# Last pair's numerators kept in other memory, its second head between two products, and new orders in the first steps of the up and down stage

## The diff under test

The last pair's numerators go straight into their place in `xT` and are normalised there, its denominators go to a part of `x_sum`, and its reciprocals stand at the ends of steps 4 and 5. Waits for the last pair become waits for the pairs that a block reads. On TensorE its second head's numerators move from between steps 0 and 1 to between the seventh and fourth product of step 1. ScalarE's and VectorE's orders in steps 1 and 2 are rewritten.

```diff
--- before.py
+++ after.py
@@ -239,6 +239,7 @@
         block = ctx.enter_context(nc.Block())
 
         w_bd = x_sum[:, 0, 0, 0:3 * feat]
+        last_den = x_sum[:, T3 - T2, :, :].rearrange("p k t -> p (k t)")[:, 0:seq]
         xT_v = xT[:, :].rearrange("p (k t) -> p k t", k=k_tiles)
         qT_ps = qn_ps[:, 0:2 * BANK]
         num_ps = (qn_ps[:, 2 * BANK:4 * BANK], qT_ps)
@@ -255,6 +256,14 @@
 
         def halves(rows):
             return rows.rearrange("p (a n) -> p a n", a=2)
+
+        def heads_of(p):
+
+            return bass.ds((p % k_tiles) * n_tok + (p // k_tiles) * seq, seq)
+
+        def pairs_of(x):
+
+            return -(-(x + 1) * block_cols // seq) * k_tiles
 
         def rows_of(h):
             return slice(h * head_dim, (h + 1) * head_dim)
@@ -426,7 +435,7 @@
 
             def first_x_sums():
 
-                pool.wait_ge(xT_ok, 2 * k_tiles)
+                pool.wait_ge(xT_ok, pairs_of(0))
                 add = nc.gpsimd.tensor_tensor
                 add(operand(0, T1), x_half(0, 0, 1), x_half(0, 0, 0), ALU.subtract).then_inc(x_sum_pool, 1)
                 add(operand(0, T3), x_half(0, 1, 1), x_half(0, 0, 1), ALU.subtract).then_inc(x_sum_pool, 1)
@@ -538,13 +547,22 @@
                 nc.scalar.activation(halves(den[rows, :]), nums(h)[rows_of(1 - h), :, :], ACT.Copy,
                                      bias=DEN_EPS).then_inc(den_ok, 1)
 
+            def keep_last_num(h):
+
+                act.wait_ge(num_ok, 2 * last_pair + h + 1)
+                rows = rows_of(h)
+                nc.scalar.activation(halves(xT[rows, heads_of(last_pair)]), nums(h)[rows, :, :], ACT.Copy
+                                     ).then_inc(den_ok, 1)
+                nc.scalar.activation(halves(last_den[rows, :]), nums(h)[rows_of(1 - h), :, :], ACT.Copy,
+                                     bias=DEN_EPS).then_inc(den_ok, 1)
+
             def xo_split(x, k):
 
                 if x >= n_blocks:
                     act.wait_ge(out_act, 2 * (x - n_blocks + 1))
                     act.wait_ge(out_dve, 2 * (x - n_blocks + 1))
                 else:
-                    act.wait_ge(xT_ok, k_tiles * 2 if x == 0 else n_pairs)
+                    act.wait_ge(xT_ok, pairs_of(x))
                 if k in (T2, T1, T3, T4):
                     if x == 0:
                         act.wait_ge(x_sum_pool, 4)
@@ -578,7 +596,7 @@
                 if st.fresh(q - RING):
                     act.wait_ge(d_spilled[q % RING], 16 * st.spills(q - RING))
                 if q == RING - 1:
-                    act.wait_ge(xT_ok, n_pairs)
+                    act.wait_ge(xT_ok, last_pair)
                 nc.scalar.activation(d_ring[:, q % RING, 0, :, :], d_raw[:, :, :], ACT.Copy).then_inc(d_hi_ok, 1)
 
             def gate(q):
@@ -672,14 +690,14 @@
             tap(0, 2)
             q_features(last_pair, 1)
             d_split(0)
-            keep_num(last_pair, 0)
+            keep_last_num(0)
             keep_c21(0)
-            keep_num(last_pair, 1)
             tap(1, 0)
             gate(0)
             tap(1, 1)
             tap(1, 2)
             g_split(0)
+            keep_last_num(1)
             keep_c21(1)
             w_split(3, 0)
             act.wait_ge(pads_ok, 1)
@@ -691,14 +709,18 @@
                 gate(q - 1)
                 if real:
                     tap(q, 0)
+                if q == 2:
+                    tap(q, 1)
+                    g_split(q - 1)
                 if st.fresh(q + 1):
                     w_split(q + 1, 1)
                 if change:
                     xo_split(x + 1, B11)
-                g_split(q - 1)
+                if q > 2:
+                    g_split(q - 1)
                 if real and i == 0:
                     xo_split(x, B22)
-                if real:
+                if real and q > 2:
                     tap(q, 1)
                 if st.fresh(q - 1):
                     d_split(q - 1)
@@ -788,8 +810,19 @@
             def normalise(p):
 
                 dve.wait_ge(rden_ok, 2 * (p + 1))
-                at = (p % k_tiles) * n_tok + (p // k_tiles) * seq
-                nc.vector.tensor_tensor(xT[:, bass.ds(at, seq)], num[:, :], den[:, :], ALU.mult).then_inc(xT_ok, 1)
+                nc.vector.tensor_tensor(xT[:, heads_of(p)], num[:, :], den[:, :], ALU.mult).then_inc(xT_ok, 1)
+
+            def invert_last(half):
+
+                dve.wait_ge(den_ok, 4 * n_pairs)
+                some = slice(half * n_half, (half + 1) * n_half)
+                nc.vector.reciprocal(last_den[:, some], last_den[:, some]).then_inc(rden_ok, 1)
+
+            def normalise_last():
+
+                dve.wait_ge(rden_ok, 2 * n_pairs)
+                rows = xT[:, heads_of(last_pair)]
+                nc.vector.tensor_tensor(rows, rows, last_den, ALU.mult).then_inc(xT_ok, 1)
 
             def keep_kv(p):
                 dve.wait_ge(kv_ok, 2 * (p + 1))
@@ -822,7 +855,7 @@
                     dve.wait_ge(out_act, 2 * (x - n_blocks + 1))
                     dve.wait_ge(out_dve, 2 * (x - n_blocks + 1))
                 else:
-                    dve.wait_ge(xT_ok, n_pairs)
+                    dve.wait_ge(xT_ok, pairs_of(x))
                 if x > 1:
                     dve.wait_ge(xo_lo_dve, st.low(x - 1, T4))
                 else:
@@ -946,29 +979,32 @@
             keep_c12(1)
             g_low(0)
             clip(1)
+            keep_c11(2)
+            activate(1)
+            w_low(3, 0)
             w_sums(3)
-            w_low(3, 0)
-            for q in range(2, st.total + 1):
+            g_low(1)
+            w_low(3, 1)
+            keep_c22(2)
+            d_low(1)
+            w_sums(4)
+            w_low(4, 0)
+            keep_c12(2)
+            clip(2)
+            for q in range(3, st.total + 1):
                 x, i = divmod(q, ff_pairs)
                 real = q < st.total
                 change = real and i == ff_pairs - 1 and x + 1 < LAYERS * n_blocks
-                if q == 2:
-                    keep_c11(q)
                 activate(q - 1)
-                if real and q > 2:
+                if real:
                     keep_c11(q)
                 g_low(q - 1)
                 if real and i == 0 and x > 0:
                     xo_low(x, B22)
                 if st.fresh(q + 1):
                     w_low(q + 1, 1)
-                if q == 3:
-                    invert(last_pair, 1)
-                    normalise(last_pair)
                 if st.fresh(q - 1):
                     d_low(q - 1)
-                if q == 2:
-                    invert(last_pair, 0)
                 if change:
                     xo_low(x + 1, B11)
                 if st.fresh(q + 2):
@@ -989,6 +1025,10 @@
                     keep_c12(q)
                 if q < st.per_layer:
                     clip(q)
+                if q in (4, 5):
+                    invert_last(q - 4)
+                if q == 5:
+                    normalise_last()
                 if change:
                     xo_low(x + 1, T3)
                     xo_low(x + 1, T4)
@@ -1228,12 +1268,12 @@
             numerators(last_pair, 0)
             up_fourth(0)
             up_third(0)
-            numerators(last_pair, 1)
             up_first(1)
             up_second(1)
             up_sixth(1)
             up_fifth(1)
             up_seventh(1)
+            numerators(last_pair, 1)
             up_fourth(1)
             up_third(1)
 
```

## What the kernel has to compute

```python
def phi(x):                                   # x: 576 x 64 per head, w_phi: 64 x 128
    proj = x @ w_phi
    proj = proj - max(abs(proj), axis=-1)
    return concat([exp(proj), exp(-proj)], -1)
kv  = phi(k).T @ v
num = phi(q) @ kv
den = phi(q) @ sum(phi(k), rows) + 1e-6
x = num / den                                 # heads side by side: 2304 x 512
h = x @ moe_w_in;  x = where(h > 0, h, exp(min(h, 0)) - 1) @ moe_w_out      # 512 -> 2048 -> 512
h = x @ moe2_w_in; x = (h * clip(h + 3, 0, 6) / 6) @ moe2_w_out
```

## Where the time went without the edit

| | us |
|---|---|
| time, median of 3 runs | 971.03 (969.93 to 971.04) |
| time of the profiled execution | 970.02 |
| its span in the profile | 968.1 |
| TensorE busy | 955.3 (99%) |
| VectorE busy | 561.5 (58%) |
| ScalarE busy | 453.3 (47%) |
| TensorE in the chain that ended last | 95% |

### One profiled run, no edit

How to read it: one execution, slowest core, us unless ns; L and a number is a source line. 1 busy time by engine, 2 the same in 40 slices (tenths; PEclk the granted TensorE clock), 3 DMA queues, 4 the chain that set the end, 5 groups by cost and what they waited for, 6 DMA issues and landing times.

```text
span 968.1 us, 14656 instructions
## 1 busy us (share of the span) xinstructions
PE 955.3 (99%) x5798; PEld 893.8 (92%) x5798; DVE 561.5 (58%) x580; ACT 453.3 (47%) x617; POOL 91.9 (9%) x68
## 2 busy tenths in 40 slices
PE   9999999998899999999999999999999999999998
PEld 9999999997799999999999999999999999999997
DVE  5888889857675653536434486667534344433332
ACT  5666688764444542335323264544543234333332
POOL 2222387610000000000000000000000000000000
PEclk9999999999999999999999999999999999999999
DMA  5222222473467683545445236575876453655411
GB/s 174 81 81 81 79 74 78 149 286 141 185 234 270 231 330 133 226 156 203 183 176 212 114 141 233 223 293 203 320 283 263 161 224 135 239 199 226 163 45 65
DMA packets 45603, 176.57 MB, mean 182 GB/s; under 512 B 23408, under 2 KB 23536, under 8 KB 33264
## 3 DMA queue, kind: packets, MB, share of 16 engines
q1 hardware_dynamic: 45408, 175.65, 48.9%
q10 hardware_dynamic: 144, 0.20, 0.1%
HBM read 124.98 MB, written 50.86 MB: 182 GB/s over the span
## 4 chain that ended last, share of the span: by engine, by line
PE 95%; DVE 3%; ACT 1%; issue 0%; ACTq 0%; POOL 0%; DVEq 0%; POOLq 0%
PE out_ps L1160 39%; PE up_ps L1133 35%; PE qn_ps L1102 6%; PE kv_ps L1075 5%; PE proj_ps L1010 5%; PE qn_ps L1091 2%; PE kv_ps L1078 1%; DVE g_lo L883 1%; PE qn_ps L1212 0%; PE kv_ps L1059 0%; DVE w_ring L858 0%; DVE den L786 0%; DVE t_up L875 0%; ACT g_hi L600 0%; DVE d_ring L868 0%
## 5 line engine op out<-in xcount | busy, mean ns | idle before, releaser
L1160 PE MATMUL out_ps<-g_hi,d_ring 128*128 128x512 f32 (+1 forms) x1536 | 378.3, 336 | 0.2 <-DVE g_lo L883 0.2
L1133 PE MATMUL up_ps<-xo_hi,w_ring 128*128 128x384 f32 x1344 | 360.2, 336 | 6.8 <-DVE h_up L905 4.8
L1160 PEld LDWEIGHTS out_ps<-g_hi,d_ring 128*128 128x128 f32 x1536 | 268.5, 189 | 30.4 <-DVE g_lo L883 0.6
L1160 PE MATMUL out_ps<-g_lo,d_ring 128*128 128x512 f32 (+1 forms) x768 | 257.9, 336 | 0.0
L1133 PEld LDWEIGHTS up_ps<-xo_hi,w_ring 128*128 128x128 f32 x1344 | 246.1, 189 | 8.9 <-issue 8.7
L1133 PE MATMUL up_ps<-xo_lo,w_ring 128*128 128x384 f32 x672 | 225.7, 336 | 0.0
L1160 PEld LDWEIGHTS out_ps<-g_lo,d_ring 128*128 128x128 f32 x768 | 145.4, 189 | 15.3
L1133 PEld LDWEIGHTS up_ps<-xo_lo,w_ring 128*128 128x128 f32 x672 | 126.7, 189 | 0.1
L607 ACT ACTIVATE taps<-up_ps 128x384 f32<-128x384 f32 x144 | 69.9, 485 | 117.3 <-PE up_ps L1133 117.2
L910 DVE TENSOR_TENSOR h_up<-taps,up_ps 128x384 f32<-128x384 f32 x48 | 26.6, 554 | 166.5 <-PE up_ps L1133 166.5
L883 DVE TENSOR_TENSOR g_lo<-t_up,g_hi 128x1536 fp32r<-128x1536 f32 x48 | 84.4, 1758 | 52.5 <-ACT g_hi L600 52.5
(11 more groups left out here) (95 smaller groups left out, 939.7 us busy)
## 6 DMA issues: line engine op xcount, KB each, us to landing
w_ring<-up_split SPq DMA_DIRECT2D x32, 1792.0 KB, 7.6
d_ring<-down_split SPq DMA_DIRECT2D x32, 1024.0 KB, 9.3
up_split<-w_ring SPq DMA_DIRECT2D x16, 1792.0 KB, 6.7
down_split<-d_ring SPq DMA_DIRECT2D x16, 1024.0 KB, 8.8
qk_raw<-qk SPq DMA_DIRECT2D x32, 320.0 KB, 2.9
w_raw<-w_up SPq DMA_DIRECT2D x16, 512.0 KB, 8.7
d_raw<-w_down SPq DMA_DIRECT2D x16, 512.0 KB, 6.8
v_ones<-v SPq DMA_DIRECT2D x16, 320.0 KB, 3.6
```

Source lines behind the costliest of these rows:

```text
L1133: last = nc.tensor.matmul(up_ps[:, bank, 0:HALF], w_ring[:, q % RING, s, cols], o[:, b, k, :], start=(first and m == 0), stop=(m == 5), sk ...
L1160: last = nc.tensor.matmul(out_ps[:, at:at + piece.stop - piece.start], d_ring[:, q % RING, s, r, cols], g[:, q % 2, r, piece], start=(i == ...
```

## A guess before measuring

The prediction took TensorE to bound the kernel, with gains only in its waits in steps 1 to 3 and the slow clock: 971.0 - 8.5 + 1.1 = 963.6 us, range 961.8 to 967.0 us.

## On the chip

The edit saved 0.96% of the run time.

The changed kernel takes 961.19 us (median of 4, 960.99 to 961.47), the kernel before 970.56 us (median of 4) on the same chip: 0.9904 of it, 95% interval 0.9893 to 0.9916.

A forecast was written before the change was run, and what follows sets the result against it.

The forecast's parts named there:

- What bounds the kernel, and where the time can be won: TensorE, busy nearly throughout, sets the end; only its waits in steps 1 to 3 can be won, 8.5 us with slow clock.
- a pool of 6.8 + 1.7 us: TensorE, steps 1 to 3: 4.8 us waiting for VectorE's sums, 2.0 us for ScalarE's taps, 1.7 us of slow clock.
- the three waits for ScalarE's taps: TensorE's waits of 2.0 us in all, to go by step 2's earlier tap, the unheld split and the moved numerators.
- step 2's gain: VectorE in step 2 loses a reciprocal of 1.95 us and its sum moves forward, against a TensorE wait of 1.8 us.
- the new costs of 1.1 us: VectorE idles about 2 us before step 2's first sum; step 2's last and step 3's second sum may come late, estimated 1.1 us.
- the five of the forecast: TensorE's waits in steps 1 to 3: two for VectorE's second sum, three for ScalarE's taps, 6.8 us in all.
- The reciprocals' new place, put at nothing: VectorE in steps 4 and 5: the moved reciprocals should fit its slack, with no cost counted.
- The start: The time of the kernel before from which the forecast subtracts: 971.0 us.
- The other side: Reciprocals in steps 4 and 5 make VectorE's later sums late, with slow clock after each wait: 972.9 us; chance of slower 0.03.

## Afterwards

### Why the prediction was right in its direction and too small in its size

**What bounds the kernel, and where the time can be won: right.** The forecast was that the change can win only TensorE's waits in steps 1 to 3 and the slow clock behind the longest of them, a pool of 6.8 + 1.7 us. After the change the trace lists no wait in these steps, and the granted clock is 1.00 throughout them. The span fell by 8.6 us.

**The main cause: the last pair's two reciprocals and its product stood on VectorE, in steps 2 and 3, ahead of sums that TensorE needed.** With only these three put back into steps 2 and 3, the changed kernel went from 961.2 to 966.2 us, and waits of 1.8 and 2.5 us returned, with a stretch of 4.8 us at a granted clock of 0.64, for 18 matmuls that take 3.1 us at 1.00. These are the two levels of 2.4 and 1.2 GHz, with the stretch partly at each. Of the 9.4 us this part is the largest. In steps 4 and 5 the same instructions cost next to nothing: no wait of TensorE is listed from there to the end.

**The other parts.** The forecast gave the three waits for ScalarE's taps to three causes, and each came back when its cause was put back. Holding ScalarE's weight split for the last pair, on top of the early reciprocals, gave 968.3 us, 2.1 us more, and a tap's wait of 0.5 us. The old orders of ScalarE and VectorE in step 2 alone cost 1.0 us (962.15 us), with a tap's wait of 0.8 us as the only one in steps 1 to 3. The second head's numerators back between steps 0 and 1 alone cost 1.0 us (962.15 us), with a tap's wait of 0.7 us. The forecast gave step 2's gain to the removed reciprocal and also to the sum moved forward; the second was not needed, since with the old order and the reciprocals in steps 4 and 5 the wait for that sum stayed away.

**The step that failed: the new costs of 1.1 us.** The forecast took VectorE's 2 us of idling ahead of step 2's first sum, with the weight sums behind it, to make two later sums, step 2's last and step 3's second, late by 1.1 us together. The idling is there (2.05 us), and both sums come at the moment at which TensorE wants them (they end at 236.33 and 249.96 us), but the lateness is not worth more than 0.35 us: in the changed kernel two matmuls take 0.76 us at 236.13, where pairs beside them take 0.51, and two take 0.61 at 249.90:

```profile
235.61 0.51 PE L1173 MATMUL up_ps<-xo_hi,w_ring 128*128 128x384 f32 x2
...
236.13 0.76 PE L1173 MATMUL up_ps<-xo_hi,w_ring 128*128 128x384 f32 x2
...
249.90 0.61 PE L1173 MATMUL up_ps<-xo_hi,w_ring 128*128 128x384 f32 x2
```

The forecast does not say how the 1.1 us was made up, so why it was too high stays open. One thing would make a sum of durations too high. VectorE's ten instructions from 229.04 us to the end of step 2's last sum at 236.33 have durations that add to 7.91 us, in 7.29 us of time: most begin some 0.08 us before the record of the one ahead ends. The Trainium skill, VectorE: DVE Perf Modes, section "Two Vector instructions with no wait between them", says that a held instruction is one that starts only when every earlier one has finished. The trace shows that these ones did not wait so long: 0.6 us over the ten.

**The pool was also read too low.** A wait is listed from the end of the last matmul's record, 0.34 us after its start, while in a full stream the next matmul starts after 0.17 us. In the kernel before:

```profile
216.53 0.34 PE L1133 MATMUL up_ps<-xo_hi,w_ring 128*128 128x384 f32 x1
217.54 0.41 PE L1133 MATMUL up_ps<-xo_hi,w_ring 128*128 128x384 f32 x1 [0.67 <-ACT taps L607]
```

The two starts lie 1.01 us apart instead of 0.17, so 0.84 us are lost where 0.67 are listed. With about 0.17 us for each of six waits (the five of the forecast, and one of 0.2 us for the gate's low part that went too) the pool is 1.0 us larger. Between the end of step 0's products and the down products of step 4 the same work took 52.8 us before (209.32 to 262.14) and 43.7 us after (209.66 to 253.33), 9.1 us less. About half a microsecond of that doesn't reach the span (8.6 us): the changed kernel came to step 1 0.3 us later, and from the down products of step 4 to the end it took 0.2 us longer.

**The reciprocals' new place, put at nothing, cost 0.2 us.** The forecast had them fit VectorE's slack in steps 4 and 5. Behind the one of step 4, VectorE's second sum of step 5 came about 0.1 us later than its place in step 4 would give, and one pair of matmuls took 0.70 us in place of 0.51:

```profile
281.27 0.70 PE L1173 MATMUL up_ps<-xo_hi,w_ring 128*128 128x384 f32 x2
```

With the reciprocals back in steps 2 and 3 the stretched pair was gone: no such pair between 262 and 330 us took over 0.54 us.

**The start was not the profiled execution's.** The forecast subtracted from 971.0 us, a median of three, what it read from an execution of 970.0 us. The four executions beside the result had a median of 970.56 us. Thirteen timed executions of the kernel before fall in two groups: seven at 969.8 to 970.0 us with a mean clock of 0.998, and six at 970.9 to 971.2 us with 0.996. The change takes away the waits behind which the clock falls, so it probably takes more from the second group; that is not shown, but the four executions of the changed kernel lie within 0.5 us of each other. Less the cost that was not there (0.75 us) and the waits' hidden part (1.0 us), with the 0.2 us of step 5, the forecast of 963.6 would have been 962.1 us, and 961.1 us from the profiled execution's 970.0; its counterpart after the change took 961.3 us.

**The other side.** The forecast gave slower by over 0.2% a chance of 0.03, by reciprocals in steps 4 and 5 that make later sums late. They came between the clamp and the gate's product in VectorE's order, where it had been waiting for about 1.5 us, and apart from the 0.2 us in step 5 moved no sum into TensorE's way. The 972.9 us given for that outcome is 973.0 by its own terms (963.6 + 2 x 4.7).

### What to carry to other kernels

Work that nothing needs for a while, but that stands ahead of a small copy or sum that the busiest engine waits for, can cost nearly its full duration: here waits of 1.8 and 2.5 us came from work of 1.95 and 2.7 us. Find the step in which the engine that does this work idles anyway and move it there, if need be by giving its data memory of its own. When the pool is counted from a trace, count start to start of the waiting engine and not only the listed idle time. Take the trace's own execution as the start of the sum, and look whether the timed executions fall in groups.

### What was not expected of the hardware

The clock fell behind a wait of 1.8 us in one execution of the kernel before, and in two others only behind the wait of 3.0 us in the next step, with 1.8 us passing at full clock. With the reciprocals back, three executions at a mean clock of 0.998 took 965.9 to 966.8 us, and one at 1.000 took 965.1 us. So which wait is followed by slow matmuls changes between executions of one kernel and, by their mean clocks, whether one is does too. The Trainium skill, TensorE: Matmul & The Clock Gate, section "Part 1: The HAM clock gate (the "warmup" mystery)", says that what the gate looks at runs on independently of the kernel's start, and so the point where the clock changes varies; these executions agree. It says too that only two levels occur. In the execution whose clock fell behind the 1.8 us wait, a window of 4 us, partly at each, has a granted clock of 0.57, and a slow matmul starts 0.32 us behind the one ahead of it, a fast one 0.17 us, close to the ratio of 1.2 and 2.4 GHz:

```profile
239.00:243.00 4.00, 4.00 (x16) 3.96 (x15) 2.13 (x3) 2.13 (x3) 0.00 (x0) 0.57 1.00 416
240.65 0.53 PE L1133 MATMUL up_ps<-xo_hi,w_ring 128*128 128x384 f32 x1
240.97 0.53 PE L1133 MATMUL up_ps<-xo_lo,w_ring 128*128 128x384 f32 x1
```

A slow stretch can cost less than the time by which it slows the matmuls when another wait follows: in the execution with the stretch behind step 2's wait, about 1.4 us of step 3's waits went (3.0 to 2.1 us and 0.5 us to nothing).
